# The first layer of the last stage made by Strassen's seven block products for two groups of 1,024 tokens

**Profiler page.** How to read it: one execution, slowest core, us unless ns; L and a number is a source line. 1 busy time by engine, 2 the same in 40 slices (tenths; PEclk the granted TensorE clock), 3 DMA queues, 4 the chain that set the end, 5 groups by cost and what they waited for, 6 DMA issues and landing times.

```text
span 712.9 us, 14007 instructions
## 1 busy us (share of the span) xinstructions
PE 689.3 (97%) x5005; PEld 592.3 (83%) x5005; DVE 426.7 (60%) x608; ACT 289.7 (41%) x530; POOL 150.9 (21%) x186
## 2 busy tenths in 40 slices
PE   5989898999999999999999999999999999999998
PEld 4777787778999999988888888888888888888886
DVE  6999999976777777786654334433443443344332
ACT  2324243430655555565444233433432343334322
POOL 8644444313655444420000000000000000000000
PEclk9999999999999999999999999999999999999999
DMA  8988888154576666645333000400030030001001
GB/s 336 372 302 297 293 299 288 69 208 145 170 259 230 226 220 218 211 146 155 91 66 78 12 0 0 88 0 0 14 75 0 0 77 12 0 0 45 1 0 46
DMA packets 56382, 89.93 MB, mean 126 GB/s; under 512 B 35426, under 2 KB 42270, under 8 KB 51108
## 3 DMA queue, kind: packets, MB, share of 16 engines
q1 hardware_dynamic: 46304, 74.03, 31.3%
q10 hardware_dynamic: 7236, 9.67, 3.8%
q0 software_dynamic: 2816, 5.88, 2.6%
HBM read 73.07 MB, written 17.32 MB: 127 GB/s over the span
## 4 chain that ended last, share of the span: by engine, by line
PE 78%; DVE 10%; issue 6%; DMA 2%; POOL 2%; ACT 1%; DVEq 0%; ACTq 0%; SPq 0%; POOLq 0%; PEldq 0%
PE psum L1225 24%; PE psum L1223 24%; PE psum L1224 24%; PE psum L1128 3%; DVE attention L646 3%; DVE attention L665 2%; DVE attention L682 2%; DVE attention L673 1%; DMA attention<-wrkv_dram 1%; POOL attention L507 1%; PE psum L1140 1%; PE psum L1077 1%; PE psum L1219 1%; PE psum L1087 1%; DMA last<-wm_in_dram 1%
## 5 line engine op out<-in xcount | busy, mean ns | idle before, releaser
L876 DVE SCALAR_TENSOR_TENSOR last<-last,psum 128x512 f32<-128x512 f32 x96 | 66.0, 688 | 145.1 <-ACT last L1019 145.1
L1019 ACT ACTIVATE last<-psum,three 128x512 f32<-128x512 f32 x96 | 66.2, 689 | 151.1 <-PE psum L1225 151.1
L1223 PE MATMUL psum<-xT_hi,wm_hi 128*128 128x512 f32 x288 | 112.1, 389 | 0.5 <-DVE xT_lo L861 0.5
L1225 PE MATMUL psum<-xT_hi,wm_lo 128*128 128x512 f32 x288 | 112.0, 389 | 0.0
L1224 PE MATMUL psum<-xT_lo,wm_hi 128*128 128x512 f32 x288 | 112.0, 389 | 0.0
L1223 PE MATMUL psum<-g_hi,wm_hi 128*128 128x512 f32 x288 | 112.0, 389 | 0.0
L1224 PE MATMUL psum<-g_lo,wm_hi 128*128 128x512 f32 x288 | 112.0, 389 | 0.0
L1225 PE MATMUL psum<-g_hi,wm_lo 128*128 128x512 f32 x288 | 112.0, 389 | 0.0
L880 DVE TENSOR_TENSOR g_lo<-last,g_hi 128x512 fp32r<-128x512 f32 x96 | 66.5, 693 | 67.3 <-ACT g_hi L1022 67.3
L1022 ACT CAST g_hi<-last 128x512 fp32r<-128x512 f32 x96 | 59.7, 622 | 75.2 <-DVE last L876 75.2
L1223 PEld LDWEIGHTS psum<-xT_hi,wm_hi 128*128 128x128 f32 x288 | 54.1, 188 | 12.1 <-issue 1.0
(11 more groups left out here) (162 smaller groups left out, 1138.5 us busy)
## 6 DMA issues: line engine op xcount, KB each, us to landing
experts<-w_in_dram SPq DMA_DIRECT2D x17, 1536.0 KB, 6.8
attention<-wrkv_dram SPq DMA_DIRECT2D x24, 1024.0 KB, 7.6
attention<-wrkv_dram SPq DMA_DIRECT2D x24, 260.0 KB, 4.2
last<-wm_in_dram SPq DMA_DIRECT2D x16, 384.0 KB, 3.3
xa_dram<-attention ACTq DMA_DIRECT2D x24, 192.0 KB, 2.6
xb_dram<-attention ACTq DMA_DIRECT2D x24, 192.0 KB, 3.9
x_in<-xb_dram SPq DMA_DIRECT2D x60, 64.0 KB, 2.3
out_dram<-last SPq DMA_DIRECT2D x5, 768.0 KB, 3.8
```

Source lines behind the costliest of these rows:

```text
L876: nc.vector.scalar_tensor_tensor(out=g6[i], in0=rel[i], scalar=6.0, in1=FP[i], op0=ALU.min, op1=ALU.mult).then_inc(g6_done, 1)
L1019: nc.scalar.activation(rel[i], FP[i], ACT.Relu, bias=three[:, 0:1]).then_inc(rel_done, 1)
L1223: pe.matmul(dst, a_hi, b_hi, start=first, stop=False)
L1225: return pe.matmul(dst, a_lo, b_hi, start=False, stop=last)
```

**Timings so far.**

| | before |
|---|---|
| median of three runs | 715.69 us |
| the profiled execution | 714.63 us, its span 712.9 us |
| PE (TensorE matmuls) busy | 689.3 us, 97% |
| PEld (weight loads) busy | 592.3 us, 83% |
| DVE (VectorE) busy | 426.7 us, 60% |
| ACT (ScalarE) busy | 289.7 us, 41% |
| POOL (GpSimd) busy | 150.9 us, 21% |
| moved by DMA | 89.93 MB, mean 126 GB/s |

**Task.**

```python
def _moe2_ref(x, w_in, w_out):            # x [3072, 384], w_in [384, 2048], w_out [2048, 384], all float32
    h = x @ w_in
    relu6 = np.clip(h + 3.0, 0.0, 6.0)
    g = h * relu6 / 6.0
    return (g @ w_out).astype(np.float32)
```

**Patch.** The first and the last group of 512 tokens are computed as before. The four groups between them become two wide groups of 1,024 tokens. In a wide group the hidden blocks are taken in pairs; two blocks of weights by two of the three input blocks by two halves of the tokens form a 2 x 2 by 2 x 2 block product, which is made with seven products and sums of blocks (Winograd's form) in place of eight. GpSimd forms the weight sums `S1` to `S4` during the first group, VectorE the token sums `T1` to `T4` once for each wide group; sums are split into high and low parts like all operands. The third input block is multiplied as before. Products share the banks `XB` and 1: after each step ScalarE copies a bank to SBUF, TensorE adds the next product in the same bank, and VectorE adds the copy to a second product. The second layer's weights are no longer kept: they are loaded and split again for each wide group and for the last group, into a ring of four. Token blocks are turned as before, with four transfers for each 512 tokens in place of twelve. All groups are written out without loops. The diff, cut to its core (`ready(x, n)` and `free(x, n, depth)` are waits on a count; `high`/`low` write the parts of a token block into `xs_hi`/`xs_lo`; `flush` scales an output into `o_sb`, two banks on ScalarE and one on VectorE):

```diff
-GROUPS = N // GT
+WIDE = 2
+GROUPS = 2 * WIDE + 2
+TWOS = K2 // 2
 RAW = 3
+RING = 4
 SLOTS = 6
-AHEAD = 2
-CLEAR = 7
...
+        A12, K20, A11, A22, K21, S1, S2, S3, S4 = range(9)
+        B11, B21, K2A, T2, T3, T1, T4, B22, K2B = range(9)
...
+        TP_FIRST = [psum[:, 3, :], psum[:, 1, :], psum[:, 2, :]]
+        FP = [psum[:, i, :] for i in range(2)]
+        OP = [[psum[:, i, :] for i in (4, 5, 6)], [psum[:, i, :] for i in (7, 2, 3)]]
+        XB = psum[:, 0, :]
...
+        def banks(w, p):
+
+            return [psum[:, i, :] for i in ((7, 2, 3) if w == 0 and p == 0 else (1, 1, 1))]
...
+            def load_block(n):
+
+                if n >= RAW:
+                    ready(sp, wol_done, n - RAW)
+                    if n - RAW < K2:
+                        sp.wait_ge(sr_done, (n - RAW) // 2 + 1)
+                wide = slice(0, WF) if n < K2 else slice(KD * P, WF)
+                sp.dma_start(wm_raw[n % RAW][:, 0:wide.stop - wide.start], wm_in[:, n % K2, wide]).then_inc(wm_raw_in[n % RAW], 16)
...
+            def weight_sums(p):
+
+                e, o = (2 * p) % RAW, (2 * p + 1) % RAW
+                for n in (2 * p, 2 * p + 1):
+                    pool.wait_ge(wm_raw_in[n % RAW], 16 * (n // RAW + 1))
+                if p:
+                    pool.wait_ge(sl_done, p)
+                a12, a11 = wm_raw[e][:, 0:P], wm_raw[e][:, 2 * P:3 * P]
+                a22, a21 = wm_raw[o][:, 0:P], wm_raw[o][:, 2 * P:3 * P]
+                s1, s2, s3, s4 = (s_raw[:, i, :] for i in range(4))
+                nc.gpsimd.tensor_tensor(s1, a21, a22, ALU.add).then_inc(s_step, 1)
+                nc.gpsimd.tensor_tensor(s3, a11, a21, ALU.subtract).then_inc(s_step, 1)
+                pool.wait_ge(s_step, 3 * p + 2)
+                nc.gpsimd.tensor_tensor(s2, s1, a11, ALU.subtract).then_inc(s_step, 1)
+                pool.wait_ge(s_step, 3 * p + 3)
+                nc.gpsimd.tensor_tensor(s4, a12, s2, ALU.subtract).then_inc(sr_done, 1)
...
+            def row_sums(w):
+
+                ready(dve, xt_done, KD * (2 * w + 2) - 1)
+                b11, b12, b21, b22 = (x_T[:, i, :] for i in range(4))
+                nc.vector.tensor_tensor(t_raw[0], b12, b11, ALU.subtract).then_inc(t_done, 1)
+                dve.wait_ge(t_done, 4 * w + 1)
+                nc.vector.tensor_tensor(t_raw[1], b22, t_raw[0], ALU.subtract).then_inc(t_done, 1)
+                nc.vector.tensor_tensor(b12, b22, b12, ALU.subtract).then_inc(t_done, 1)
+                dve.wait_ge(t_done, 4 * w + 3)
+                nc.vector.tensor_tensor(t_raw[2], b21, t_raw[1], ALU.subtract).then_inc(t_done, 1)
...
+            def bend(u, x):
+
+                ready(dve, rel_done, u)
+                nc.vector.scalar_tensor_tensor(out=c_sb[:, u % 4, :], in0=rel[u % 2][:], scalar=6.0, in1=x,
+                                               op0=ALU.min, op1=ALU.mult).then_inc(g6_done, 1)
+
+            def rest_of(u):
+
+                ready(dve, ghi_done, u)
+                nc.vector.tensor_tensor(g_lo[:, u % 3, :], c_sb[:, u % 4, :], g_hi[:, u % 3, :].bitcast(F32),
+                                        ALU.subtract).then_inc(glo_done, 1)
...
+            split_out(0)
+            for f in range(K2):
+                if f + 2 < K2:
+                    split_first(f + 2)
+                if f + 1 < K2:
+                    split_out(f + 1)
+                bend(f, FP[f % 2])
+                rest_of(f)
+                if f % 2 == 0:
+                    split_sums(f // 2)
+                if f == 4:
+                    squares(0)
+                if f == 8:
+                    squares(1)
+                if f == 10:
+                    row_sums(0)
+                if f in (11, 12, 13):
+                    i = 2 * (f - 11)
+                    split_rows(0, (i, i), (i + 1, i + 1))
+            split_rows(0, (6, T4), (7, B22), (8, K2B))
+
+            for w in range(WIDE):
+                for p in range(TWOS):
+                    q, c = TWOS * w + p, [c_sb[:, j, :] for j in range(4)]
+                    y1, y2, y3 = banks(w, p)
+                    unit = wide_unit(w, p, 0)
+                    late = q > 0
+                    if late:
+                        bend(unit - 1, c[3])
+                    dve.wait_ge(p1_done, q + 1)
+                    nc.vector.tensor_tensor(c[0], y1, p1_sb[:], ALU.add).then_inc(c11_done, 1)
+                    bend(unit, c[0])
+                    if late:
+                        rest_of(unit - 1)
+                    for i in range(2):
+                        split_out(wide_block(w, p, i))
+                    if p == 0:
+                        ready(dve, yf_done, K2 - 1 if w == 0 else unit - 3)
+                        flush(max(2 * w - 1, 0))
+                    if p == 1 and w:
+                        ready(dve, yf_done, wide_unit(w, 0, 0) - 1)
+                        flush(2 * w)
+                    rest_of(unit)
+                    if p == 2:
+                        squares(2 * w + 2)
+                    if p == 4 and w < WIDE - 1:
+                        squares(2 * w + 3)
+                    if p == 5 and w < WIDE - 1:
+                        row_sums(w + 1)
+                    if p == TWOS - 1:
+                        if w < WIDE - 1:
+                            split_rows(w + 1, (0, B11), (1, B21), (2, T2), (3, T3))
+                        else:
+                            for k in range(2):
+                                low(k, x_T[:, 2 * k, :], xs_hi[:, k, :], KD + 9 * WIDE + k)
+                    dve.wait_ge(c21p_done, q + 1)
+                    dve.wait_ge(u2_done, q + 1)
+                    nc.vector.tensor_tensor(c[1], y2, u2_sb[:], ALU.add).then_inc(c21_done, 1)
+                    bend(unit + 1, c[1])
+                    if p == TWOS - 1:
+                        if w < WIDE - 1:
+                            split_rows(w + 1, (4, K2A))
+                        else:
+                            low(2, x_T[:, 4, :], xs_hi[:, 2, :], KD + 9 * WIDE + 2)
+                    rest_of(unit + 1)
+                    dve.wait_ge(c12p_done, q + 1)
+                    dve.wait_ge(u4_done, q + 1)
+                    nc.vector.tensor_tensor(c[2], y3, u4_sb[:], ALU.add).then_inc(c12_done, 1)
+                    bend(unit + 2, c[2])
+                    dve.wait_ge(c22p_done, q + 1)
+                    dve.wait_ge(p7_done, q + 1)
+                    nc.vector.tensor_tensor(c[3], XB, p7_sb[:], ALU.add).then_inc(c22_done, 1)
+                    rest_of(unit + 2)
+                    if p == TWOS - 1 and w < WIDE - 1:
+                        split_rows(w + 1, (5, T1), (6, T4), (7, B22), (8, K2B))
...
+            for w in range(WIDE):
+                for p in range(TWOS):
+                    q, c = TWOS * w + p, [c_sb[:, j, :] for j in range(4)]
+                    y1, y2, y3 = banks(w, p)
+                    unit = wide_unit(w, p, 0)
+                    if p == 1 and w:
+                        ready(act, yf_done, wide_unit(w, 0, 0) - 1)
+                        flush(2 * w)
+                    act.wait_ge(c11p_done, q + 1)
+                    if q:
+                        act.wait_ge(c22_done, q)
+                    nc.scalar.copy(p1_sb[:], XB).then_inc(p1_done, 1)
+                    act.wait_ge(c11_done, q + 1)
+                    raised(unit, c[0])
+                    if q:
+                        high_of(unit - 1)
+                    act.wait_ge(u2p_done, q + 1)
+                    if q:
+                        act.wait_ge(c12_done, q)
+                    nc.scalar.copy(u2_sb[:], XB).then_inc(u2_done, 1)
+                    act.wait_ge(p7p_done, q + 1)
+                    nc.scalar.copy(p7_sb[:], y2).then_inc(p7_done, 1)
+                    for i in range(2):
+                        split_out(wide_block(w, p, i))
+                    if p == 0:
+                        ready(act, yf_done, K2 - 1 if w == 0 else unit - 3)
+                        flush(max(2 * w - 1, 0))
+                    high_of(unit)
+                    if p == TWOS - 1:
+                        if w < WIDE - 1:
+                            split_rows(w + 1, B11, B21, T2, T3)
+                        else:
+                            for k in range(2):
+                                ready(act, xt_done, KD * (2 * WIDE + 1) - 1)
+                                high(k, x_T[:, 2 * k, :])
+                        act.wait_ge(c21p_done, q + 1)
+                        if w < WIDE - 1:
+                            split_rows(w + 1, K2A)
+                        else:
+                            high(2, x_T[:, 4, :])
+                    act.wait_ge(c21_done, q + 1)
+                    raised(unit + 1, c[1])
+                    act.wait_ge(u4p_done, q + 1)
+                    nc.scalar.copy(u4_sb[:], XB).then_inc(u4_done, 1)
+                    high_of(unit + 1)
+                    act.wait_ge(c12_done, q + 1)
+                    raised(unit + 2, c[2])
```

(224 more changed lines are left out.)

244 lines of the change are left out of this document (174 added, 70 removed).

**Estimate beforehand.** The prediction took TensorE to set the last stage's time: 715.7 - 10.8 saved + 5 of waits = 709.9 us, put at 709.3 because part of the waits can hide, with 704 to 716 holding it 8 times in 10.

**After the run.** The kernel now needs 1.3% more time.

The changed kernel takes 724.58 us (median of four runs, 723.95 to 726.58) against 715.07 us before (714.37 to 717.66): ratio 1.0131, 95% interval 1.0097 to 1.0165. The profiled execution took 726.58 us, with a span of 724.8 us.

A forecast was written before the change was run, and what follows sets the result against it.

The forecast's parts named there:

- TensorE sets the pace: Last stage, 442 to 567 us: TensorE busy every microsecond, 0.225 us per matmul; VectorE busy about 50 of 125 us.
- 48 matmuls save 10.8 us: Wide groups: 11 products in place of 12 per pair, 48 matmuls fewer at 0.225 us, 10.8 us saved.
- the extra vector work costs 2 us in the first group: First group: VectorE's passes, splits and waits sum to 68 us against 65 of TensorE, so 2 us lost.
- GpSimd's sums 1 us at the start: At the start, GpSimd's weight sums hold back the next weight loads: 1 us lost.
- most pairs cost TensorE nothing: Wide-group pairs: shared-bank copies fall beside second-layer blocks of 2 us; VectorE about 9.4 us against TensorE's 15.5.
- The 2 us between the wide groups: Between wide groups, nine splits stand in both engines' queues ahead of the copy TensorE waits for: 2 us lost.
- The forecast's strongest way to the other side: Shared-bank chain late in all 16 pairs, 0.8 us each, with the 5 us: 717.7 us; slower by over 0.5% had 0.11.
- the 5 us of the other terms: Losses summed: 2 us in the first group, 2 us between the wide groups, 1 us at the start.

The follow-up runs named there:

- the early split: Changed kernel with the 128 first-layer weight columns of odd hidden blocks split two blocks ahead, not with the second layer's weights one block ahead: 723.45 us.
- another order in VectorE's queue: On top of the early split, VectorE's first-group queue takes activation product, first-layer split two blocks on, low part, then second-layer split: 721.67 us.

**Why the prediction was wrong.**

The forecast was 709.3 us, within 704 to 716, faster; the kernel came out 9.5 us slower than the kernel before, at 724.58 us.

The main cause: in the first group of 512 tokens TensorE is held up by VectorE, which got the passes for the block products and works through its queue in order, behind splits and late loads. In 65 us of this group 235 matmuls start in place of 285, 11.3 us lost, as much as the 10.9 us that 48 fewer matmuls save in the whole kernel. With GpSimd's weight sums, the loads' waits on them and 21 passes of VectorE (token sums, splits of tokens and of the weight sums) taken out of this group, the first-layer columns of odd blocks split two blocks ahead, and the first pair of the wide groups filled with second-layer work, the kernel took 713.88 us, and the first group lost 1.9 us in place of 12.2.

- That TensorE sets the pace and that 48 matmuls save 10.8 us was right: 5,005 became 4,957, and start to start is 0.2267 us before. When the waits were taken away together the time fell 1.1 us below the kernel before.
- That the extra vector work costs 2 us in the first group and GpSimd's sums 1 us at the start was the step that failed. The profiled execution lost 12.2 us there. VectorE's work was added up as a total, 68 against 65 us of TensorE's. The total was not far off: from 317 to 384 us, with 14 of the 16 blocks, VectorE is busy 50.6 us and waits 9.6 us for rounded activations. What it leaves out is when each piece is done. VectorE takes its instructions in order, so an activation product that TensorE needs stands behind a split that waits for its load: VectorE stood 6.5 us at such splits, once because the load had waited for GpSimd's sums and twice because it was issued behind four token transfers. GpSimd slows VectorE: the 384-column split took 701 ns on average there, and 553 ns with the sums left out. TensorE needs each product at its time; it now has two banks for the hidden blocks where it had three, and no run tested what the third is worth. No one of these is the whole: without the sums and their waits the kernel took 722.2 us, without the 21 passes 720.7, and with the early split and another order in VectorE's queue 721.7.
- That most pairs cost TensorE nothing was right: from 412 to 480 us it does not wait, although each pair goes three times through the shared bank. But the first pair has second-layer blocks for only two of its four slots. This is in the diff (`if j < 2`) and was not in the sum. It lost 5.0 us: 33 matmuls in 12 us. With the same two blocks spread over the four slots 45 started in 12 us, the pair lost 2.2 us, and the kernel took 722.75 us.
- The 2 us between the wide groups were about right (2.4 us from 513 to 525 us). The other places after the first pair were not seen: 1.0 us at 481 us, behind the token sums; 1.0 us at 646 us, where the last group starts and waits for the last addition in the bank; 1.3 us at 653 us, where TensorE waits for a split of 1,024 columns (1.23 us) before the last group's second block. Together with the seam and small ones they are 6.4 us, over half of the saving.
- The clock was not priced. After each of three waits of 1.8 to 2.7 us TensorE ran at half clock for some 3 us: 4.2 us of 23.6 in the profiled execution.
- The forecast's strongest way to the other side put the loss into every pair, 0.8 us each, and gave 717.7 us. Its sum was wrong: 16 x 0.8 = 12.8 us together with the 5 us of the other terms give 722.7 us; 717.7 leaves the 5 us out. That 722.7 lies near the measured time is luck: the pairs were the part that worked.

How much of the first group's 12.2 us belongs to each of these things can be told only roughly. By the medians the early split alone gave 1.1 us, the sums left out 2.4 and the 21 passes left out 3.9; with 1.8 for the filled first pair that is 9.2, against 10.7 us for all together, and this difference is not clear of the spread of the executions. In the profiled executions the first group lost 9.5, 9.3 and 6.5 us with these three edits in place of 12.2, so 2.7, 2.9 and 5.7 us less: 11.3 together, against 10.3 for all at once. The passes are the largest share by both counts.

**What to carry to other kernels.**

A saving on the bounding engine is paid out only where the engines that feed it have slack at that moment: do the sum for each stage, and for an in-order queue ask of every instruction that the bounding engine waits for what stands before it and whether that can itself be waiting for a load; the same question goes for the queue that issues the loads. At the seams of a pipeline (first pass, last pass, change of shape) check that the work that hides a chain exists there. When one edit moves a wait to another producer on the same engine, look for the cause in the engine's queue and not in that producer: here 6.6 us of waits for a weight split became 6.2 us for two other products of VectorE.

**What the runs showed of the hardware.**

GpSimd and VectorE slow each other when both read two operands in SBUF. At 320 us in the changed kernel:

```profile
319.89 0.76 POOL L750 TENSOR_TENSOR s_raw<-wm_raw 128x128 f32<-128x128 f32 x1
320.26 0.94 DVE L1029 TENSOR_TENSOR wo_lo<-wm_raw,wo_hi 128x512 fp32r<-128x512 f32 x1
320.73 0.79 POOL L752 TENSOR_TENSOR s_raw<-s_raw,wm_raw 128x128 f32<-128x128 f32 x1
321.12 0.68 DVE L1035 SCALAR_TENSOR_TENSOR c_sb<-rel,psum 128x512 f32<-128x512 f32 x1
321.59 0.46 POOL L754 TENSOR_TENSOR s_raw<-wm_raw,s_raw 128x128 f32<-128x128 f32 x1
```

The same groups of VectorE's splits from 317 to 384 us, when GpSimd's sums are left out:

```profile
L1025 DVE TENSOR_TENSOR wo_lo<-wm_raw,wo_hi 128x512 fp32r<-128x512 f32 x8 | 5.5, 687 | 0.0
...
L1025 DVE TENSOR_TENSOR wo_lo<-wm_raw,wo_hi 128x384 fp32r<-128x384 f32 x8 | 4.4, 553 | 0.0
```

With the sums they take 722 and 701 ns. A GpSimd sum takes 0.46 us where no split of VectorE lies beside it. The product with one operand in PSUM keeps its 0.68 us, and GpSimd beside it its 0.46. The Trainium skill, "GPSIMD Engine Reference", section Specifications, says that GpSimd shares its SBUF interfaces with VectorE, with contention for VectorE instructions with two SBUF inputs. The trace agrees: 0.94 us for the 512-column split beside the sums, 0.69 without them.

The half clock does not follow a wait every time. The same wait of 2.0 us in the first pair was followed by half clock in the profiled executions of the changed kernel and of the one without the sums, and not in those with the early split, without the 21 passes, and with the other order. Executions of one kernel differ too: the changed kernel's mean granted clock was 0.993, 0.995, 0.995 and 0.998, and its times 726.58, 723.95, 725.03 and 724.12 us.
